# Stage one in six steps of 512 tokens, and a fourth chunk of attention in the prologue

## The diff under test

Stage one takes six steps of four chunks. The prologue takes one burst more, the outputs of chunk 3 with the scores and sums of chunk 4, between the first and the second eight products of tile 6. The bursts of stage one stand at slots 1, 2, 4, 5, 7, 9 and then at every second slot, instead of at every second slot from 0. The loads, GpSimd's, ScalarE's and VectorE's work for chunks 3 and 4 come earlier in their programs, and a chunk's scaling is prepared one slot ahead of its burst. `y2_h0` and `y2_l0` change places with `angle`, `g2` and `g2_h` in SBUF. The diff, cut to its core:

```diff
--- before.py
+++ after.py
@@ -37,7 +37,8 @@
 SLOW_TOKENS = 4
 W_LEAST, W_MOST = 0.5, 2.0
 SUB = 64
-STEPS = (3, 3, 4, 3, 4, 3, 4)
+STEPS = (4, 4, 4, 4, 4, 4)
+FIRST_BURSTS = (1, 2, 4, 5)
...
-    assert STEPS[0] == HC and FIRST_CHUNK[NSTEP] == NCH and WIDE == G
+    EARLY = STEPS[0]
+    assert EARLY == HC + 1 and FIRST_CHUNK[NSTEP] == NCH and WIDE == G
...
     over_x = sb("over_x", [P, KT * HC * P - 2 * G])
+    y2_h[0] = sb("y2_h0", [P, KT, G], F32R)
+    y2_l[0] = sb("y2_l0", [P, KT, G], F32R)
     angle = sb("angle", [P, 2, G])
     g2 = sb("g2", [P, 2, G])
     g2_h = sb("g2_h", [P, 2, G], F32R)
     assert 2 * KT * WIDE == 6 * G
-    y2_h[0] = sb("y2_h0", [P, KT, G], F32R)
-    y2_l[0] = sb("y2_l0", [P, KT, G], F32R)
...
-    bursts, k_at, raw_at, scaled_at, z_at, x_at = {}, {}, {}, {}, {0: HC + 1}, {}
+    bursts, k_at, raw_at, scaled_at, z_at, x_at = {}, {}, {}, {}, {}, {}
     step_of = [j for j in range(NSTEP) for _ in range(STEPS[j])]
-    for n in range(HC, NCH):
-        slot = 2 * (n - HC)
+
+    def burst_slot(n):
+        n -= EARLY
+        return FIRST_BURSTS[n] if n < len(FIRST_BURSTS) else FIRST_BURSTS[-1] + 2 * (n - len(FIRST_BURSTS) + 1)
+
+    for n in range(EARLY, NCH):
+        slot = burst_slot(n)
         bursts[slot] = (n + 1 if n + 1 < NCH else None, n)
-        if n + 2 < NCH:
-            k_at[slot], raw_at[slot + 1], scaled_at[slot + 1], z_at[slot + 2] = n + 2, n + 2, n + 2, n + 2
+        if n + 1 < NCH:
+            k_at[0 if n == EARLY else burst_slot(n - 1)] = n + 1
+            raw_at[slot - 1], scaled_at[slot - 1], z_at[slot] = n + 1, n + 1, n + 1
         last_used = NF * (step_of[n] - 1) - 1
-        x_at.setdefault(min(max(slot + 3, last_used), last_used + NF - 1), []).append(n)
+        x_at.setdefault(min(max(slot + 3, last_used), last_used + NF), []).append(n)
...
         turn_over(0)
-        turn_over(1)
-        turn_over(2)
         load_krT(4)
         load_kr(4)
         load_v(4)
-        for n in range(HC, NCH):
+        turn_over(1)
+        turn_over(2)
+        load_krT(5)
+        load_kr(5)
+        load_v(5)
+        turn_over(3)
+        for n in range(EARLY, NCH):
...
-        decay_first(3)
-        pool.wait_ge(s_wtl, 4)
         times_u(3)
         times_r(3)
+        pool.wait_ge(s_kur, 4)
+        decay_first(3)
+        pool.wait_ge(s_dec0, 4)
+        scale_k(4)
         diagonal(3)
-        scale_k(4)
+        pool.wait_ge(s_diag, 1)
+        decay_first(4)
+        pool.wait_ge(s_dec0, 5)
         times_u(4)
         times_r(4)
-        decay_first(4)
+        diagonal(4)
+        pool.wait_ge(s_diag, 2)
+        decay_first(5)
         low(0)
...
-            if n == HC:
+            if n == EARLY:
                 act.wait_ge(s_stl, NWO + 7)
...
@@ -753,18 +771,20 @@
         copy_y(1)
         x_high(0)
         w34_high(4)
-        piece(4)
         w3t_high(6)
         copy_y(2)
+        piece(4)
+        w34_high(5)
+        w3t_high(7)
         piece(5)
         x_high(1)
-        w34_high(5)
-        w3t_high(7)
+        copy_y(3)
         x_high(2)
-        w34_high(6)
         for i in range(6, 10):
             start_piece(i)
+        w34_high(6)
         w34_high(7)
+        x_high(3)
         copy_a(0)
         piece(6)
...
         take_sums(2)
         scale_r_dims(3)
         w3t_low(5)
+        sum_kur(3)
+        scale_k_dims(4)
+        scale_r_dims(4)
+        take_sums(3)
+        w3t_low(6)
         w34_low(4)
         x_low(0)
         piece(4)
-        w3t_low(6)
+        x_low(1)
         piece(5)
-        x_low(1)
-        sum_kur(3)
         w3t_low(7)
+        x_low(2)
         w34_low(5)
-        x_low(2)
-        take_sums(3)
+        sum_kur(4)
         w34_low(6)
-        scale_k_dims(4)
+        x_low(3)
+        take_sums(4)
         gate(0)
         w34_low(7)
-        scale_r_dims(4)
         piece(6)
...
@@ -1342,6 +1365,8 @@
                 w34_highs(f, t)
             if f == WHOLE + 1:
                 burst(1, 0)
+            if f == WHOLE + EARLY:
+                burst(EARLY, EARLY - 1)
...
             ins.then_inc(s_w34, 1)
         pe.wait_ge(s_stl, NWO + 2)
-        pe.wait_ge(s_xl, HC)
+        pe.wait_ge(s_xl, EARLY)
```

## The program it belongs to

```python
for t in range(S):                                   # r, k, v: (4, 8, 768, 48)
    kt, vt, rt = (k[:, :, t], v[:, :, t], r[:, :, t])
    cur = np.einsum('bhd,bhe->bhde', u[None] * kt, vt)
    y[:, :, t] = np.einsum('bhd,bhde->bhe', rt, state + cur)
    state = w[None, :, :, None] * state + np.einsum('bhd,bhe->bhde', kt, vt)
...
x = y as (3072 tokens, 384)
a = x @ w1; b = x @ w2                               # 384 x 1024 each
x = ((a * b) @ w3) @ w_out                           # 1024 x 1024, 1024 x 384
h = x @ w_in; g = h * np.cos(h)                      # 384 x 2048
out = g @ moe2_w_out                                 # 2048 x 384
```

## Where the time went without the edit

| | us |
|---|---|
| time, median of 3 runs | 789.76 (789.26 to 791.92) |
| the profiled execution: its own time | 789.46 |
| the profiled execution: its span | 788.0 |
| TensorE busy | 782.1 (99% of the span) |
| VectorE / ScalarE / GpSimd busy | 429.9 / 376.2 / 349.4 |
| VectorE busy in the 10 us from 20, 30, 40, 50 | 9.74, 9.78, 9.78, 7.50 |
| `x_high`, `x_low` of a chunk, median, from 30 to 60 us | 0.513, 0.793 |
| VectorE from 36.34, 47.44, 48.02, 48.61, 49.38 us: r scaled, state, decayed, mask, state | 0.69, 0.55, 0.56, 0.74, 0.56 |
| idle time of TensorE that the waits show | 2.3 |

### One profiled run, no edit

How to read it: one execution, slowest core, us unless ns; L and a number is a source line. 1 busy time by engine, 2 the same in 40 slices (tenths; PEclk the granted TensorE clock), 3 DMA queues, 4 the chain that set the end, 5 groups by cost and what they waited for, 6 DMA issues and landing times.

```text
span 788.0 us, 15798 instructions
## 1 busy us (share of the span) xinstructions
PE 782.1 (99%) x6500; PEld 674.0 (86%) x6500; DVE 429.9 (55%) x639; ACT 376.2 (48%) x647; POOL 349.4 (44%) x278
## 2 busy tenths in 40 slices
PE   8999999999999999999999999999999999999998
PEld 6999999888998889998888888888888888888886
DVE  7987755444545433123388555546554554654553
ACT  4534222222222212223467667656665765665664
POOL 2647766565656652222134434324333442433432
PEclk9999999999999999999999999999999999999999
DMA  9775344342434321202221010000001001001001
GB/s 334 272 248 169 90 151 149 94 141 78 145 99 145 91 86 32 71 18 63 61 80 41 1 41 0 1 28 14 1 1 40 1 1 40 1 1 40 1 1 40
DMA packets 47594, 57.32 MB, mean 73 GB/s; under 512 B 21793, under 2 KB 34210, under 8 KB 47522
## 3 DMA queue, kind: packets, MB, share of 16 engines
q1 hardware_dynamic: 34898, 45.83, 18.0%
q10 hardware_dynamic: 12624, 10.49, 4.2%
HBM read 46.86 MB, written 9.44 MB: 71 GB/s over the span
## 4 chain that ended last, share of the span: by engine, by line
PE 95%; DMA 2%; POOL 1%; issue 1%; DVE 0%; ACT 0%; DVEq 0%; SPq 0%; POOLq 0%; ACTq 0%
PE p_h L1166 25%; PE p_acc L1166 12%; PE p_a L1166 12%; PE p_b L1166 12%; PE p_out L1388 8%; PE p_out L1385 8%; PE p_out L1384 8%; PE p_y L1206 2%; PE p_s L1190 2%; PE p_y L1202 1%; PE p_acc L1315 1%; DMA stage_a<-in_moe_w 1%; PE p_acc L1301 1%; PE p_acc L1304 1%; PE p_kv L1194 1%
## 5 line engine op out<-in xcount | busy, mean ns | idle before, releaser
L628 POOL TENSOR_TENSOR g_l<-g,g_h 128x512 fp32r<-128x512 f32 x96 | 149.9, 1561 | 241.6 <-ACT g_h L816 241.6
L492 POOL TENSOR_TENSOR g_l<-g,g_h 128x384 fp32r<-128x384 f32 (+1 forms) x56 | 71.2, 1272 | 133.2 <-ACT g_h L665 133.2
L1115 DVE TENSOR_TENSOR g<-angle,p_h 128x512 f32<-128x512 f32 x96 | 65.8, 686 | 109.1 <-ACT angle L825 109.1
L1385 PE MATMUL p_out<-g_h,wq_h 128*128 128x512 f32 x288 | 112.0, 389 | 0.0
L1166 PE MATMUL p_h<-y_h,wi_l 128*128 128x512 f32 x288 | 112.0, 389 | 0.0
L1166 PE MATMUL p_h<-y_l,wi_h 128*128 128x512 f32 x288 | 112.0, 389 | 0.0
L1166 PE MATMUL p_h<-y_h,wi_h 128*128 128x512 f32 x288 | 112.0, 389 | 0.0
L1384 PE MATMUL p_out<-g_h,wq_l 128*128 128x512 f32 x288 | 112.0, 389 | 0.0
L967 DVE TENSOR_TENSOR g<-g,p_b 128x384 f32<-128x384 f32 (+1 forms) x56 | 34.2, 610 | 112.6 <-PE p_b L1166 111.6
L816 ACT CAST g_h<-g 128x512 fp32r<-128x512 f32 x96 | 59.7, 622 | 67.4 <-PE p_out L1388 42.2
L660 ACT COPY g<-p_a 128x384 f32<-128x384 f32 (+1 forms) x56 | 29.4, 525 | 115.4 <-PE p_a L1166 113.5
(11 more groups left out here) (117 smaller groups left out, 1636.8 us busy)
## 6 DMA issues: line engine op xcount, KB each, us to landing
krT_raw<-in_kr_dims SPq DMA_DIRECT2D x24, 512.0 KB, 4.1
kr_raw<-in_kr_tokens SPq DMA_DIRECT2D x24, 384.0 KB, 5.0
v_raw<-in_v_tokens SPq DMA_DIRECT2D x24, 192.0 KB, 5.1
x_raw<-y_transposed SPq DMA_DIRECT2D x24, 192.0 KB, 2.5
out<-out_sb SPq DMA_DIRECT2D x17, 256.0 KB, 2.0
stage_b<-in_moe_w_in SPq DMA_DIRECT2D x8, 384.0 KB, 3.0
stage_b<-in_moe_w_out SPq DMA_DIRECT2D x8, 384.0 KB, 3.0
y_transposed<-yT ACTq DMA_DIRECT2D x24, 96.0 KB, 2.6
```

The lines of the kernel that those rows point to most:

```text
L492: nc.gpsimd.tensor_tensor(g1_l[:, n % 2, cols], g1[:, n % 2, cols], g1_h[:, n % 2, cols].bitcast(F32), ALU.subtract).then_inc(s_gl, 1)
L628: nc.gpsimd.tensor_tensor(g2_l[:, par, :], g2[:, par, :], g2_h[:, par, :].bitcast(F32), ALU.subtract).then_inc(s_g2l, 1)
L1115: nc.vector.tensor_tensor(g2[:, n % 2, :], angle[:, n % 2, :], p_h[n % 4][:, :], ALU.mult).then_inc(s_g2, 1)
L1385: mm(bank[t][:, :], wq_h[:, f, cols], g2_h[:, f % 2, :], start=False, stop=False)
```

## Expected

TensorE was taken to bound the kernel everywhere the change acts. From 789.8 us, 2.9 less for products, 2.3 more for prologue waits and 0.5 for step ends gave about 789.7 us, range 786.3 to 794.0.

## Timing with the edit

The edit cost 3.1% of the run time.

The changed kernel took 814.00 us, median of 6 runs, against 789.66 us for the kernel before: a ratio of 1.0309 (95% interval 1.0296 to 1.0322), some 24 us slower where I had forecast no difference, and far outside my range.

A forecast was written before the change was run, and what follows sets the result against it.

The forecast's parts named there:

- Product time: Stage one's blocks of nine matmuls: 296.6 us before, 293.8 us with six steps of 512, 2.9 us less.
- Step ends: Ends of later steps: last burst two slots ahead, 8.4 us against a 7.7 us DRAM trip; 0.5 us over all steps.
- The prologue: Before stage one: TensorE waits some 2.3 us in all, for the new burst's data and chunk 3's return through DRAM.
- the extra burst's data: New burst in the prologue: VectorE's scaling of r and sums of chunk 3 take 3.3 us against 2.8, about 0.5 us waiting.
- the four weight loads: Prologue: issued in the same microseconds as chunk 3's trip through DRAM, they add 1 us or so.
- The burst itself: One burst of about 1.9 us moves from a slot of step one into the prologue, which costs nothing by itself.
- The strongest other side: Weight loads and VectorE delay chunk 3 by 3 us more, five step ends wait 0.5 us each: 794.6 us; slower 0.26.

## Looking back

### Why the prediction was wrong

**The main cause.** The kernel took 814.0 us and not 789.7 because TensorE waited for other work in two places, each worth about 10 us. (1) The extra chunk in the prologue: with the old prologue put back and the wide steps kept, the kernel went from 814.0 to 804.6 us. (2) The split of a step's last chunks in the last slot of the step before, one later than in the kernel before: with that one number put back it went to 803.8 us. With both put back it took 793.7 us. (The kernels with the old prologue leave chunk 3's x out and take chunk 2's twice: they price the extra chunk, but compute something else.) The second is an order of work on ScalarE and VectorE. In the first, three waits of TensorE stand one behind the other, for VectorE, for its own instructions and for chunk 3's return, and no run gives each its price in time. Neither lies in the products or in the steps' width, which stayed as changed in all of these runs.

**Product time: right.** I counted 2.9 us less, as a block of nine matmuls takes 2.04 us at 512 tokens and 1.56 us at 384. A step without waits in the run with the split put back took 57.7 us: 24 blocks of 2.04 and four bursts of 2.2 us. The gain is there, and small beside what was lost.

**Step ends: priced at 0.5 us, measured at 10.2 us** (814.0 to 803.8; in the trace 8.4 us of waits and 1.9 us at half clock). I compared the trip through DRAM (7.7 us) with the two slots that it has (8.4 us), and the trip did fit: the last load of step one landed at about 120.2 us, 2 us before TensorE needed x. What I didn't read was the other limit in the same line of the diff, `NF` for `NF - 1`. It puts the split in slot 7, in ScalarE's program behind tile 7's rounding, which needs VectorE's `gate`, which needs `up_b(7)`, and in VectorE's program behind `gate` and, at all step ends but the last, two scalings. From the end of `up_b(7)` TensorE has one block left (2.04 us). At the last step end gate, rounding, high part and low part took 0.7 + 0.6 + 0.5 + 1.3 us; at the three before it `gate`, the two scalings and the low part took 0.6 + 0.6 + 0.6 + 1.6. About 1 us of each is a low part that took 1.3 to 1.6 us beside GpSimd's low part of tile 7 instead of 0.56; with the split one slot earlier it took 0.56 again. So each step end waited, 1.5 us at most at the later four and 2.8 us at the first, where two chunks were left to split; behind that one the granted clock fell to half and two blocks took 3.25 and 2.77 us instead of 2.04.

**The prologue: priced at 2.3 us, measured at 9.4 to 10.1 us** (814.0 to 804.6, and 803.8 to 793.7 with the split put back). Three terms were too small or missing, each by two to four microseconds:

- VectorE. I gave it 0.5 us for the extra burst's data; TensorE waited 2.6 us. I had the rows that show VectorE busy 9.7 of every 10 us, and still summed its operations as if they could begin at once and at their usual length. Two scalings for chunk 4 stood ahead of chunk 3's sums where I had counted one, and that one took 1.53 us beside GpSimd instead of 0.69.
- A stop of 3.6 us inside the extra burst, which I had no term for: TensorE's next instructions came late (the last section shows how the trace tells this). With chunk 5's loads moved behind chunk 3's way through DRAM, it fell to 1.4 us and stage one began 2.3 us earlier. Behind the 3.6 us stop the clock was at half for about 3 us.
- Chunk 3's load: 6.6 us where chunk 2's had been 3.0. I gave the four weight loads 1 us. With these moved behind as well, the load took 2.4 us and no longer decided, but stage one began only 1.1 us earlier: TensorE ran at half clock from 47 to 53 us in that run and had just then finished W3.

In the changed kernel's trace TensorE waited 2.6, 3.6 and, at the start of stage one, 2.9 us: 9.1 us one behind the other. Taking away one didn't give its length back, as the next wait grew or the clock fell behind it: the last of these runs was under 3 us faster (814.0 to 811.3), while taking the extra chunk out of the prologue made 9.4.

**The burst itself: right** that moving it costs no products, but where it lands matters. With the prologue and the split both put back, 3.5 us of loss remain instead of 2.9 us of gain. Step one then lost 6.7 us: 1.8 us ahead of the burst in slot 1, for chunk 5's k, which GpSimd had just then scaled (the changed kernel, with one burst less in step one, has no such wait); 2.6 us stopped inside the burst in slot 2; and 1.6 us at half clock behind it. The stop in slot 2 stands in the changed kernel too. I had looked at dense bursts only for whether their loads would be back. Shifting TensorE's instructions by 88 tiny products took the stop out of slot 2 and left smaller ones, 1.2 and 0.7 us, in two other bursts.

**The strongest other side, 794.6 us, was of the right kind and a fifth of the size.** It named the weight loads, VectorE and the step ends, but as 0.5 us per step end and 3 us in the prologue. The range was as narrow as if I had followed each engine's program through the new order; I had followed only TensorE's and the DRAM trip.

The sum, by spans: the start of stage one 14.0 us later, less 2.2 us for the burst that moved, is 11.8 us (more than the 9.4 to 10.1 us above, as the kernels with the old prologue lose time in step one that the changed kernel doesn't); step one 6.2 us (61.9 us against 23 x 2.04 + 4 x 2.2 = 55.7); the four steps behind it 8.5 us over 57.7 us each; products 2.9 us less: 23.6 us, where the spans differ by 23.2.

### What to carry to other kernels

When a transfer has been shown to return in time, follow the operation that uses it through its own engine's program: what stands ahead of it there, and what does that wait for? An engine that is busy 9.7 of 10 us in a stretch has no place for more work, even if another engine is the one at 99%; work put ahead of its deadline there moves all that follows. And when TensorE stops in a run of small matmuls with nothing to wait for, count its instructions up to there and look at the instruction queue. A gain of 2.9 us that is spread over a whole stage is easily outweighed by one number that puts 1.5 us on every step end.

### What the runs showed that I had not expected

- TensorE can stop inside a burst of small matmuls because its own instructions come late. In the kernels with six steps there are twelve stops of over half a microsecond inside a burst; before the change no such stop shows. In all six whose stream was not padded, slot 2's burst stopped (2.6 to 3.7 us) behind the same 1,096 matmuls and 1,097 weight loads, at times from 78.7 to 88.1 us, and the extra burst, in the four that have it, behind 720 and 720. With the semaphore instructions that TensorE's trace also holds these are 1,473 and 2,241 instructions, 768 or 3 x 256 apart. With the 88 products in front (176 matmuls and 176 weight loads) the two stops stand behind 1,217 and again 2,241, so at the same distances in the stream and in other bursts of the program. And each of the twelve ended 1.25 to 1.55 us after a packet on the instruction queue q8 had landed. In the changed kernel these landed at 49.97 us, ahead of the resumption at 51.52, and at 89.32, ahead of 90.68 (the DMA view of 49 to 50 us and of 88 to 89 us):

```profile
q8 instruction: 1, 0.02, 5.5%
...
q8 instruction: 1, 0.02, 5.8%
```

  The Trainium skill, page "Runtime: NRT & Kernel Launch", section "Instruction fetch mechanics", says that an engine fetches its instructions over a DMA queue in blocks of 16 KiB (256 instructions) and that the cost of this is mostly hidden. The trace agrees with the size (49 packets and 0.80 MB on q8, stops whole multiples of 256 instructions apart); in these bursts the cost was not hidden. The stop in the extra burst fell from 3.6 to 1.4 us, and to 0.7 when the weights were moved behind too, as its packet landed 2.4 and 2.1 us earlier in the trace. Why a packet came when it did stays open.
- The half clock came behind some idle stretches and not others: after 2.8 us at 122.6 us it fell to 0.50, after 2.9 us at 60.5 us it stayed at 1.00, and after the waits of up to 1.5 us at the later step ends it never fell. Behind the 2.6 us stop in slot 2 it stayed at 1.00 in the changed kernel and fell with the old prologue and the split put back, where it cost 1.6 us. It also differs from run to run: the six runs of the changed kernel took 812.7 us at a mean granted clock of 0.996 up to 817.7 us at 0.985, where the kernel before had 0.999.
